# The order of two second matmuls in a fused attention and two-MLP kernel

## What was changed

Within a place the block of MLP2's second matmul comes ahead of the block of MLP1's second matmul. Waits, operands and everything on the other engines stay as they were.

```diff
@@ -655,10 +655,6 @@
                         sum_w_out2(j)
 
 
-                    for lag in second_lags(i, j):
-                        multiply_g1(i, phase, j, lag)
-
-
                     n, place, there = item(i, phase, j, TILES + MLP2_DELAY + LAG2)
                     if there:
                         f = place % TILES
@@ -675,6 +671,9 @@
                         pe.matmul(o_ps[:, 0:width(n)], lo, g2_hi[:, slot, 0:width(n)], start=False, stop=False)
                         mm = pe.matmul(o_ps[:, 0:width(n)], hi, g2_lo[:, slot, 0:width(n)], start=False, stop=(f == TILES - 1))
                         mm.then_inc(g2_used, 1)
+
+                    for lag in second_lags(i, j):
+                        multiply_g1(i, phase, j, lag)
 
             all_iterations(iteration)
```

## What the kernel has to compute

```python
a2k = sm(agents, k)            # softmax of scale * (agents @ k.T)
agent_v = a2k @ v
x = sm(q, agents) @ agent_v    # 12480 x 128
h = x @ moe_w_in               # MLP1, 128 x 2048
g = np.where(h >= 1, h, np.where(h <= -1, 0.0, (h + 1) ** 2 / 4.0))
y = g @ moe_w_out
h = y @ moe2_w_in              # MLP2
g = s * np.maximum(h, 0.0) ** 2 + b
out = g @ moe2_w_out
```

## Where the time went without the edit

| | |
|---|---|
| time, median of 3 (lowest to highest) | 1097.97 us (1097.64 to 1099.42) |
| span of the profiled execution | 1097.1 us |
| TensorE (PE) busy | 1081.7 us, 99% |
| weight loads (PEld) busy | 901.3 us, 82% |
| VectorE (DVE) busy | 910.9 us, 83% |
| ScalarE (ACT) busy | 926.3 us, 84% |
| GpSimd (POOL) busy | 839.1 us, 76% |
| share of TensorE in the chain that ended last | 96% |

### Profiler output for the unedited kernel

One profiled execution on the slowest core, in us unless ns is written; L12 is line 12 of the kernel. 1 busy time (PEld: TensorE's weight loads), 2 busy tenths in 40 slices (PEclk: granted clock), 3 DMA queues, 4 the chain that ended last, 5 costly groups with the idle time before them and its releaser, 6 DMA issues.

```text
span 1097.1 us, 16823 instructions
## 1 busy us (share of the span) xinstructions
PE 1081.7 (99%) x5353; PEld 901.3 (82%) x5353; DVE 910.9 (83%) x1461; ACT 926.3 (84%) x1748; POOL 839.1 (76%) x1222
## 2 busy tenths in 40 slices
PE   8899999999999999999999999999999999999998
PEld 7767888888888888888888888888888888888886
DVE  4688888888888888888888888888888888888876
ACT  3387888888888888888888888888889889888887
POOL 1677888888888888888888888888888888888850
PEclk9899999999999999999999999999999999999999
DMA  9700000000000000000000000000000000000000
GB/s 360 300 1 1 1 20 19 1 20 20 1 20 19 1 20 20 1 20 19 1 20 20 1 19 20 1 20 20 1 19 20 1 20 19 1 19 10 1 10 18
DMA packets 12152, 30.86 MB, mean 28 GB/s; under 512 B 1600, under 2 KB 8224, under 8 KB 11680
## 3 DMA queue, kind: packets, MB, share of 16 engines
q1 hardware_dynamic: 12064, 29.80, 7.7%
HBM read 23.40 MB, written 6.39 MB: 27 GB/s over the span
## 4 chain that ended last, share of the span: by engine, by line
PE 96%; DVE 2%; ACT 1%; DMA 1%; issue 0%; POOL 0%; SPq 0%; ACTq 0%; DVEq 0%; POOLq 0%
PE ps_y L606 8%; PE ps_h L645 8%; PE ps_h L647 8%; PE ps_o L674 8%; PE ps_o L676 8%; PE ps_h L646 8%; PE ps_o L675 8%; PE ps_h L624 8%; PE ps_y L608 8%; PE ps_h L625 8%; PE ps_y L607 8%; PE ps_job L468 2%; PE ps_h L493 1%; PE ps_job L476 1%; PE ps_y L521 1%; DMA sb_kv_ring<-in_k 1%
## 5 line engine op out<-in xcount | busy, mean ns | idle before, releaser
L1104 POOL TENSOR_TENSOR sb_g_lo<-sb_square,sb_g_hi 128x500 fp32r<-128x500 f32 x376 | 479.9, 1276 | 31.3
L972 DVE SCALAR_TENSOR_TENSOR ps_h<-sb_square,ps_h 128x500 f32<-128x500 f32 (+1 forms) x400 | 271.9, 680 | 117.4 <-ACT sb_square L746 115.6
L754 ACT ACTIVATE sb_g_hi<-ps_h 128x500 fp32r<-128x500 f32 (+1 forms) x400 | 235.7, 590 | 99.9 <-DVE ps_h L972 99.7
L957 DVE SCALAR_TENSOR_TENSOR sb_g_lo<-ps_h,sb_g_hi 128x500 fp32r<-128x500 f32 (+1 forms) x400 | 270.8, 677 | 23.9 <-ACT sb_g_hi L754 13.7
L962 DVE TENSOR_SCALAR sb_below<-ps_h 128x500 f32<-128x500 f32 (+1 forms) x376 | 254.0, 676 | 10.0 <-PE ps_h L625 9.4
L775 ACT ACTIVATE sb_relu<-ps_h 128x500 f32<-128x500 f32 (+1 forms) x400 | 235.6, 589 | 23.2 <-PE ps_h L647 9.8
L784 ACT ACTIVATE sb_square<-sb_relu 128x500 f32<-128x500 f32 (+1 forms) x400 | 245.9, 615 | 0.8
L746 ACT ACTIVATE sb_square<-sb_below 128x500 f32<-128x500 f32 (+1 forms) x376 | 231.5, 616 | 0.0
L1102 POOL TENSOR_SCALAR sb_g_hi<-sb_square 128x500 fp32r<-128x500 f32 x376 | 226.9, 604 | 0.0
L1101 POOL TENSOR_TENSOR sb_gate<-sb_ones 1x1 f32<-1x1 f32 x376 | 69.7, 185 | 147.7 <-ACT sb_square L784 147.7
L606 PE MATMUL ps_y<-sb_g_hi,sb_w_out_hi 128*128 128x500 f32 (+1 forms) x400 | 160.3, 401 | 1.7 <-DVE sb_g_lo L957 1.4
(11 more groups left out here) (111 smaller groups left out, 1253.7 us busy)
## 6 DMA issues: line engine op xcount, KB each, us to landing
sb_q_ring<-in_q SPq DMA_DIRECT2D x25, 250.0 KB, 2.9
sb_kv_ring<-in_v SPq DMA_DIRECT2D x12, 512.0 KB, 13.9
out<-sb_out_ring SPq DMA_DIRECT2D x24, 250.0 KB, 2.1
sb_kv_ring<-in_k SPq DMA_DIRECT2D x11, 512.0 KB, 10.0
sb_w_stage<-in_moe_w_out SPq DMA_DIRECT2D x2, 1024.0 KB, 12.0
sb_w_stage<-in_moe_w_in SPq DMA_DIRECT2D x1, 1024.0 KB, 17.0
sb_w_in<-in_moe_w_in SPq DMA_DIRECT2D x1, 768.0 KB, 13.9
sb_kv_ring<-in_k SPq DMA_DIRECT2D x2, 256.0 KB, 3.3
```

The costliest lines, as they stand in the source:

```text
L957: nc.vector.scalar_tensor_tensor(g1_lo[:, slot, 0:columns], h1_bank(n, place), 0.0, as_f32(g1_hi[:, slot, 0:columns]), ALU.max, ALU.subtra ...
L972: nc.vector.scalar_tensor_tensor(h, square1[:, place % WORK_RING, 0:width(n)], 1.0, h, ALU.min, ALU.add).then_inc(g1_summed, 1)
L1104: nc.gpsimd.tensor_tensor(g2_lo[:, place % SPLIT_RING, 0:columns], square, as_f32(hi), ALU.subtract).then_inc(g2_split, 1)
```

## Timing with the edit

Change in run time: +0.72%.

The kernel after took 1106.93 us (median of 4; 1106.72 to 1108.62) against 1098.45 us of the kernel before (median of 4), a ratio of 1.0072 (95% interval 1.006 to 1.0085). It is slower by about 8 us, and the span of the profiled execution went from 1097.1 to 1105.0 us.

A forecast was written before the change was run, and what follows sets the result against it. TensorE was taken to bound the kernel between start and tail; 23 unhidden waits at place 10 were to add 2.5 to 8.7 us to 1098 us, giving a forecast of 1105.5 us, range 1099.5 to 1109.

The forecast's parts named there:

- What bounds the kernel: Between start and tail: TensorE bounds the kernel, matmuls every 0.22 to 0.23 us, no idle time to hide a wait.
- When the copy ends: Place 10: ScalarE's order sets the output copy's start, so it still ends at 508.54, with the moved matmul due at 508.43.
- The price of one wait: Place 10, 23 times: 0.11 us if only the matmul waits, 0.34 to 0.38 if its weight load does; 2.5 to 8.7.
- The operand of MLP2: In a place late through GpSimd's probabilities: g2_lo still ends 0.8 us before the moved matmul; no gain, no loss.
- The copy of y: Place 1: VectorE's copy of y waits 0.68 us longer; a smaller cost may come, expected to be absorbed.
- The other side: Place 10: ScalarE frees o's bank a little earlier, TensorE meets no wait, time stays 1098 us; within 0.2% given 0.15.

## Review

### Why the prediction was right

Queries go through in chunks, each in 16 places, and TensorE runs eleven matmuls in a common place. The change makes TensorE's first matmul of a chunk into the bank of `o` due three matmuls, 0.68 us, earlier, while ScalarE's copy of that bank to the output ends when it did before. That is the main cause: 5.9 of the 8 us. With the new order at that one place (10) alone the kernel took 1106.2 us against 1100.1, and the place grew from 2.50 to 2.76 us in 23 chunks; with the new order everywhere but there it took 1102.0.

- **What bounds the kernel.** The forecast took TensorE as saturated in the loop, so that every wait of it would be added to the time. That held: with one more activation on ScalarE ahead of the copy, the copy came 0.51 us later and place 10 grew by 0.51 us, though ScalarE was only 83% busy.
- **When the copy ends.** The forecast said that ScalarE's own order sets the copy's start, not the last matmul into `o`, so that it would not come earlier although that matmul does. In the kernel after it still ends 1.24 us into the place. When the copy was put one instruction ahead in ScalarE's order, it ended 0.5 us earlier, the wait was gone, and the kernel took 1102.4 us with TensorE's new order untouched.
- **The price of one wait.** The forecast bounded it between 0.11 us, if only the matmul waits, and 0.34 to 0.38 us, if its weight load waits too. The weight load did wait, until 0.05 us behind the copy's end, but the loss was 0.26 us: between the starts of the matmul ahead of the pair and the one behind it 0.71 us went by instead of 0.45. The weight load went out 0.37 us late, and the next one followed 0.11 us behind it instead of 0.22 to 0.23; the forecast's upper bound had left that out. Times 23, it is 5.9 us, between the 2.5 and 8.7 us of the forecast.
- **The operand of MLP2.** It was said to come 0.8 us before it is wanted in a late place, and so to cost nothing. At place 10 that held (0.8 us before the matmul, 0.6 before its weight load), and in the 20 steady chunks no weight load waited for it. But the forecast looked at the margins of the old kernel. In the new one the operand is tightest at place 6, where in iteration 11 it came 0.34 us before the weight load was due, and in iteration 24 it came too late there: 0.54 us of idle time, and 0.39 us lost once.
- **The copy of y.** VectorE was said to wait 0.68 us longer at place 1, and the loop to absorb it. VectorE sat idle there 24 times, 17.0 us in all, where it never did before; with the old order put back at that place the idle time was gone and the chunk was 41.24 us long against 41.25. So the steady loop absorbs it. The end of the execution does not: with the old order back at place 1 the late operand of iteration 24 is gone too, and so are 0.6 us in the tail, where TensorE is no longer saturated and waits for what VectorE makes. That is 1.0 us which the forecast had at nothing.
- **The rest.** The forecast had nothing for the other places either. They lose 0.05 us a chunk, 0.01 to 0.02 each at places 1, 3, 5 and 7, which is about 1.2 us of the 8 in the whole loop, without a wait that the trace shows. With the new order at place 7 alone that place lost 0.013 of its 0.023 us. The cause is open. The three parts, 5.9, 1.0 and 1.2 us, add up to 8.1 us, where the two profiled executions differ by 7.9; the medians differ by 8.5, and the kernel before alone took 1097.64 to 1102.23 us from run to run.
- **How near the number was.** The forecast of 1105.5 us was 7.5 above the 1098, measured were 8.5. The bank of `o` alone would have made some 1104. That the number came so near is in part luck: it stood towards the dear end of its own sum, and two costs that it had at nothing, 2.2 us together, filled most of the difference.
- **The other side.** That ScalarE would free the bank earlier by itself, so that nothing changes, didn't happen: in iterations 2 to 23 the copies of the kernel after ended 1.19 to 1.28 us into the place, those of before 1.23 to 1.25.

### What to carry to other kernels

When an engine is saturated, moving work within its order is not free of cost because the amount stays the same: for each thing that moves earlier, ask when what it waits for is released, operand and buffer alike, and compare with the new due time in the worst place of the loop, not in the common one. Here one place of 16 cost three quarters of the loss. Look at the end of the execution apart: the delay of another engine that the saturated loop absorbed was paid there, with 1.0 us. The buffer's release was set by another engine's program order, and the cheap repair is there: one instruction moved on ScalarE gave back most of what the swap had cost, though no variant was faster than the old order on TensorE.

### What the runs showed of the hardware

The idle time that a weight load shows is not what the wait costs. In the new waits the weight load was idle for 0.41 us and the matmul stream lost 0.26; with the copy 0.51 us later it was 0.91 and 0.76 (3.259 us for the place against 2.497), and in the old order with the extra activation 0.24 and 0.09. Each time the difference is about 0.15 us, and the rows account for it. Undisturbed weight loads start every 0.22 to 0.23 us and take 0.19, so that 0.04 us of idle time stand before each in any case. The load that waited is followed by the next after 0.11 us (511.40 and 511.51) instead of 0.22 to 0.23, which gives back the other 0.11.

The Trainium skill says in "TensorE: Matmul & The Clock Gate", section "What happens when you issue a matmul", that weight loads may be pulled ahead of matmuls in flight while matmuls stay in program order. The trace agrees for the undisturbed steps (the weight load of L670 at 509.92 with L647, the matmul at 510.14). Where a semaphore stands before the pair, the weight load came only behind the release, 511.40 against a copy that ended at 511.35.
